# From group 2 on, the up products take x_hi and x_lo as 512 moving columns behind one w_hi tile

**Profile.** The page is one execution under the profiler, slowest core; times in us unless marked ns, Lnnn a source line. Parts: engine busy times, 40 slices in busy tenths (PEclk is TensorE's granted clock), DMA queues, the critical chain, the costliest instruction groups (busy, mean ns, idle before and its releaser), DMA issues.

```text
span 456.6 us, 10572 instructions
## 1 busy us (share of the span) xinstructions
PE 436.7 (96%) x3578; PEld 388.9 (85%) x3579; DVE 221.4 (48%) x554; ACT 175.3 (38%) x470; POOL 75.9 (17%) x81
## 2 busy tenths in 40 slices
PE   1799999999999999999999999999999999999994
PEld 1589899999999999999999998788887888877773
DVE  4879843473444244434225666752222222274762
ACT  4778624442433333334222543222222222453641
POOL 0313733330011000000000100211111111111111
PEclk9999999999999999999999999999999999999998
DMA  8999503611311031120015512481111010117400
GB/s 273 352 316 352 168 26 112 221 32 30 122 30 30 30 127 43 27 97 1 0 60 210 219 46 71 142 320 47 46 46 44 25 32 37 41 46 250 161 0 3
DMA packets 22483, 48.34 MB, mean 106 GB/s; under 512 B 3900, under 2 KB 8764, under 8 KB 22448
## 3 DMA queue, kind: packets, MB, share of 16 engines
q1 hardware_dynamic: 20048, 41.62, 26.9%
q0 software_dynamic: 2400, 6.24, 4.1%
HBM read 39.51 MB, written 9.96 MB: 108 GB/s over the span
## 4 chain that ended last, share of the span: by engine, by line
PE 91%; DVE 3%; issue 2%; ACT 2%; DVEq 1%; DMA 1%; POOL 0%; POOLq 0%; SPq 0%
PE bank L739 33%; PE pair L847 14%; PE bank L837 12%; PE bank L760 11%; PE pair L826 4%; PE bank L811 4%; PE pair L612 3%; PE bank L659 3%; PE bank L798 3%; PE bank L644 2%; PE pair L792 1%; DMA k_all<-k_all_dram 1%; DVE probs L1190 1%; ACT probs L960 1%; ACT w_hi L996 1%
## 5 line engine op out<-in xcount | busy, mean ns | idle before, releaser
L739 PE MATMUL bank<-x_hi,w_hi 128*128 128x256 f32 x432 | 125.5, 291 | 0.9 <-DVE x_lo L1214 0.3
L739 PE MATMUL bank<-x_lo,w_hi 128*128 128x256 f32 x432 | 121.9, 282 | 0.0
L739 PE MATMUL bank<-x_hi,w_lo 128*128 128x256 f32 x432 | 121.8, 282 | 0.0
L739 PEld LDWEIGHTS bank<-x_hi,w_hi 128*128 128x128 f32 x432 | 81.7, 189 | 3.8 <-issue 2.2
L739 PEld LDWEIGHTS bank<-x_hi,w_lo 128*128 128x128 f32 x432 | 81.7, 189 | 0.0
L739 PEld LDWEIGHTS bank<-x_lo,w_hi 128*128 128x128 f32 x432 | 81.5, 189 | 0.0
L1705 POOL TENSOR_TENSOR probs<-probs,rowinv 128x480 f32<-128x480 f32 x24 | 25.3, 1056 | 174.6 <-DVE rowinv L1209 174.6
L1431 DVE TENSOR_TENSOR u_lo<-bank,u_hi 128x512 fp32r<-128x512 f32 x28 | 19.3, 691 | 63.6 <-ACT u_hi L1063 63.6
L1746 POOL DMA_INDIRECT rows<-x_rows,index_next x16 | 16.7, 1041 | 174.6 <-DVE index_next L1436 121.4
L1067 ACT ACTIVATE up<-bank 128x512 f32<-128x512 f32 x28 | 16.8, 599 | 72.9 <-PE bank L837 56.1
L1258 DVE TENSOR_TENSOR h_m<-h_a,bank 128x256 f32<-128x256 f32 x36 | 15.1, 420 | 55.8 <-PE bank L739 46.4
(11 more groups left out here) (239 smaller groups left out, 792.6 us busy)
## 6 DMA issues: line engine op xcount, KB each, us to landing
e_raw<-experts_dram SPq DMA_DIRECT2D x24, 512.0 KB, 7.9
v_w<-v_dram SPq DMA_DIRECT2D x24, 192.0 KB, 2.9
w_raw<-ffn_w_dram SPq DMA_DIRECT2D x5, 768.0 KB, 10.7
k_all<-k_all_dram SPq DMA_DIRECT2D x8, 400.0 KB, 4.3
q_t<-q_dram SPq DMA_DIRECT2D x24, 128.0 KB, 3.5
x_rows<-y_rows SPq DMA_DIRECT2D x12, 256.0 KB, 2.9
out_dram<-y_rows SPq DMA_DIRECT2D x12, 256.0 KB, 2.9
v_nat<-v_nat_dram SPq DMA_DIRECT2D x3, 512.0 KB, 6.3
```

What stands on the lines that cost most here:

```text
L739: mm = pe.matmul(ring_of(gr, n)[:, 0:GT], w_parts[a][:, f, (w * KD + k) * P:(w * KD + k + 1) * P], x_parts[c][:, gr % XS, k, :], start=i = ...
```

**Timings so far.**

- Median time, 3 runs: 459.39 us
- Profiled execution, its own time: 458.44 us
- Its span in the trace: 456.6 us
- TensorE matmul busy (PE): 436.7 us, 96%
- Weight load busy (PEld), beside PE: 388.9 us, 85%
- VectorE busy (DVE): 221.4 us, 48%
- ScalarE busy (ACT): 175.3 us, 38%
- Share of PE in the chain that ended last: 91%
- of it the up products' line 739: 33%

**Task.**

```python
x = attention(q, k, v)                                  # 1536 x 512
h = np.maximum(np.maximum(x @ w1, x @ w2), x @ w3)      # 512 -> 768
x = h @ w_out                                           # 768 -> 512
# experts: each token with x @ w_skip > 0 goes to the expert of its largest gate logit
y = gate_w * (np.maximum(x @ w1[e], 0) @ w2[e]);  out = x + y
```

**Change tried.** In the units 0 to 16 of groups 2 to 6 (`gr >= 1`, `n < UPS - 1`), one matmul with a w_hi tile streams x_hi and x_lo, 2 x 256 columns, into the two halves of the bank; the product of w_lo and x_hi is added to the second half. ScalarE copies the second half to SBUF, VectorE adds the first half to it, and the maxima are then taken between SBUF tiles. The bank is free after VectorE's add. Unit 17 of each group and the whole of the first group stay as they were. ScalarE reads only one unit ahead of a step's exponentials and the others behind them, and a down unit waits for h_lo at the product that reads it.

```diff
+        HALVES_FROM = 1
+        def in_halves(gr, n):
+            return gr >= HALVES_FROM and n < UPS - 1
...
 # TensorE, bank_free
-                        pe.wait_ge(bank_read[n % 3], KF * gr + n // 3 + 1)
+                        f, w = n // 3, n % 3
+                        if w == 0:
+                            pe.wait_ge(h_a_done, KF * gr + f + 1)
+                        elif not in_halves(gr, n):
+                            pe.wait_ge((h_ab_done, h_done)[w - 1], KF * gr + f + 1)
+                        elif w == 1:
+                            pe.wait_ge(h_b_summed, nth_b(gr, f))
+                        else:
+                            pe.wait_ge(h_c_summed, nth_c(gr, f))
...
 # TensorE, up_unit
+                if in_halves(gr, n):
+                    both = ring_of(gr, n)[:, 0:2 * GT].rearrange("p (a n) -> p a n", a=2)
+                    for k in range(KD):
+                        at_k = slice((w * KD + k) * P, (w * KD + k + 1) * P)
+                        pe.matmul(both, w_hi[:, f, at_k], x_both[:, :, gr % XS, k, :], start=k == 0, stop=False)
+                        mm = pe.matmul(both[:, 1], w_lo[:, f, at_k], x_hi[:, gr % XS, k, :],
+                                       start=False, stop=k == KD - 1)
+                    mm.then_inc(unit_done, 1)
+                    return
...
 # TensorE, down_unit
-                        pe.wait_ge(h_lo_done, KF * gr + k + 1)
                     for a, c in MM3:
+                        if d == 0 and a == 1:
+                            pe.wait_ge(h_lo_done, KF * gr + k + 1)
...
 # ScalarE, step
-                for gr, n in ahead:
+                first = 1 if g >= 2 * PPB else len(ahead)
+                for gr, n in ahead[:first]:
                     unit(gr, n)
...
                     exps(g + 1)
+                for gr, n in ahead[first:]:
+                    unit(gr, n)
...
 # ScalarE, unit
+                if in_halves(gr, n):
+                    at_least(act, h_done if n % 3 == 2 else h_ab_done, KF * gr + f)
+                    act.wait_ge(unit_done, UNITS * gr + n + 1)
+                    act.copy((h_a, h_b, h_c)[n % 3][:], ring_of(gr, n)[:, GT:2 * GT]).then_inc(half_copied, 1)
...
 # VectorE
+            def sum_halves(gr, n, half):
+                dve.wait_ge(half_copied, nth_half(gr, n))
+                return dve.tensor_tensor(half[:], half[:], ring_of(gr, n)[:, 0:GT], ALU.add)
+
+            def unit_in_halves(gr, n):
+                f, w = n // 3, n % 3
+                if w == 0:
+                    sum_halves(gr, n, h_a).then_inc(h_a_done, 1)
+                if w == 1:
+                    sum_halves(gr, n, h_b).then_inc(h_b_summed, 1)
+                    dve.wait_ge(h_a_done, KF * gr + f + 1)
+                    dve.wait_ge(h_b_summed, nth_b(gr, f))
+                    at_least(dve, h_lo_done, KF * gr + max(f - 1, 0))
+                    dve.tensor_tensor(h_m[f % 2][:], h_a[:], h_b[:], ALU.max).then_inc(h_ab_done, 1)
+                if w == 2:
+                    sum_halves(gr, n, h_c).then_inc(h_c_summed, 1)
+                    dve.wait_ge(h_ab_done, KF * gr + f + 1)
+                    dve.wait_ge(h_c_summed, nth_c(gr, f))
+                    dve.tensor_tensor(h_m[f % 2][:], h_m[f % 2][:], h_c[:], ALU.max).then_inc(h_done, 1)
+                    if f >= 1:
+                        hidden_lo(gr, f - 1)
```

More of the change, by code:

```diff
@@ L143, in program @@
         at["top"] = at["block"] = ATTENTION + 4 * SET
-        x_hi = place("x_hi", [P, XS, KD, GT], F32R)
-        x_lo = place("x_lo", [P, XS, KD, GT], F32R)
+        x_both = place("x_both", [P, 2, XS, KD, GT], F32R)
+        x_hi, x_lo = x_both[:, 0], x_both[:, 1]
         h_hi = place("h_hi", [P, KF, GT], F32R)
@@ L158, in program @@
         h_a = place("h_a", [P, GT])
+        h_c = place("h_c", [P, GT])
         h_m = [place(f"h_m{i}", [P, GT]) for i in range(2)]
@@ L164, in program @@
         wo_t += [place(f"wo_t{i}", [P, FHALF]) for i in range(6, 2 * KD)]
+        at["h_b"] = at["top"]
         gate_part = place("gate_part", [P, FHALF])
+        h_b = place("h_b", [P, GT], F32, "h_b")
         EARLY_END = at["top"]
@@ L169, in program @@
         rows = place("rows", [P, DM])
-        gate_now = place("gate_now", [P, 1])
         index_now = place("index_now", [P, 1], I32)
@@ L179, in program @@
         lower8 = place("lower8", [P, NE, NE])
-        row1 = place("row1", [P, 1])
+        columns = place("columns", [P, 2 + EB])
+        row1, gate_now, a_slot_gate = columns[:, 0:1], columns[:, 1:2], columns[:, 2:2 + EB]
         place_of = place("place_of", [P, NT, 2])
@@ L228, in program @@
         a_slot_gate2 = place("a_slot_gate2", [P, EB], F32, "early_b")
-        a_slot_gate = place("a_slot_gate", [P, EB])
-        assert at["early_a"] <= EARLY_END and at["early_b"] <= R_LO + 4 * DM, at
+        assert at["early_a"] <= EARLY_END - 4 * FHALF and at["early_b"] <= R_LO + 4 * DM, at
         at["tables"] = TABLES
@@ L355, in program @@
         h_a_done, h_ab_done, h_done = sem("h_a_done"), sem("h_ab_done"), sem("h_done")
-        bank_read = (h_a_done, h_ab_done, h_done)
+        half_copied = sem("half_copied")
+        h_b_summed, h_c_summed = sem("h_b_summed"), sem("h_c_summed")
         h_hi_done, h_lo_done = sem("h_hi_done"), sem("h_lo_done")
@@ L436, in at_least, with nth_b, nth_c, nth_half @@
                 eng.wait_ge(s, n)
+        def in_halves(gr, n):
+            return gr >= HALVES_FROM and n < UPS - 1
         def ring_of(gr, n):
             return ps_ring[(UNITS * gr + n) % len(ps_ring)]
+        def nth_b(gr, f):
+            return KF * (gr - HALVES_FROM) + f + 1
+        def nth_c(gr, f):
+            return (KF - 1) * (gr - HALVES_FROM) + f + 1
+        def nth_half(gr, n):
+            return (UPS - 1) * (gr - HALVES_FROM) + n + 1
         HIGH_AT = {1: 4, 2: 5, 3: 6, 4: 7, 6: 8, 5: 9, 7: 10}
@@ L1033, in unit @@
                     gate_rows_high()
-                if n < UPS and n % 3 == 0:
+                if in_halves(gr, n):
+                    at_least(act, h_done if n % 3 == 2 else h_ab_done, KF * gr + f)
+                    act.wait_ge(unit_done, UNITS * gr + n + 1)
+                    act.copy((h_a, h_b, h_c)[n % 3][:], ring_of(gr, n)[:, GT:2 * GT]).then_inc(half_copied, 1)
+                elif n < UPS and n % 3 == 0:
                     at_least(act, h_ab_done, KF * gr + f)
@@ L1037, in unit @@
                     act.copy(h_a[:], ring_of(gr, n)[:, 0:GT]).then_inc(h_a_done, 1)
-                    if f >= 1:
-                        hidden_hi(gr, f - 1)
+                if n < UPS and n % 3 == 0 and f >= 1:
+                    hidden_hi(gr, f - 1)
                 if gr == 0 and n in HIGH_BEHIND:
@@ L1250, in step @@
                     early_choice()
+            def sum_halves(gr, n, half):
[18 more added lines that the diff above has]
+                        hidden_lo(gr, f - 1)
             def unit(gr, n):
                 f = n // 3
+                if in_halves(gr, n):
+                    unit_in_halves(gr, n)
+                    return
                 if n < UPS and n % 3 == 1:
```

**Estimate beforehand.** The prediction took TensorE to bound the kernel from the first feed-forward group to the last. It summed 459.4 - 3.4 (matmul form) + 0.6 (waits in the last group) = 456.4 us, range 454.4 to 459.8 us in 8 cases of 10.

**After the run.** About level: a run takes 0.29% more time than it did.

The changed kernel takes 460.03 us (median of 20 runs, 458.47 to 461.70) against 458.65 us for the kernel before (20 runs, 457.51 to 460.19). The ratio is 1.0029, with a 95% interval of 1.0017 to 1.0041: slower, by about 1.4 us.

The account below looks back on a forecast made before the run.

Parts of the forecast that it names:

- what bounds: First to last feed-forward group: TensorE bounds the kernel, its up products running back to back at 119 ns each.
- the direction of the form: Up units of five groups: one 512-column matmul, 228 ns, is cheaper than two of 256, 238 ns.
- the gain: 17 units of each of five groups: 340 pairs save 10 ns each, 3.4 us in all.
- 0.6 us for waits: Last group: the expert weights' splits and the routing share ScalarE and VectorE, so 0.6 us of waits is allowed.
- whether banks come free in time: Up units: a bank comes free after a copy and an add, about 0.8 us; three banks give near 2.8 us.
- 7.1 us of adds: VectorE, per group: 17 more adds at about 420 ns, off the path in some 40 us of TensorE time.
- The other side: Five groups: copies and adds queue, late banks cost about 1 us each, 461 us; slower was given 0.13.

**Why the prediction was wrong.**

Forecast were 456.4 us and a gain; measured were 460.03 us against 458.65 us, a loss of 0.3%, just above the range.

**The main cause.** At the end of group 2 TensorE waits 2.0 us in the first down unit for h_lo, the low part of the hidden values, which VectorE delivers late, and the clock falls to the 1.2 GHz level for 3.5 us, which costs 1.5 us more (22 products take 4.48 us, and 2.96 us where the clock stays full). From the last product before the wait plus its 0.12 us to the next is 2.2 us, so the event costs 2.2 + 1.5 = 3.7 us, against a gain of 2.4 us: 1.3 us lost, where the medians differ by 1.4 us. With the matmul form undone and the new readout (ScalarE's copy, VectorE's add) kept, the trace shows the same event (22 products in 4.47 us). With 1.2 us of VectorE's work (the routing's preparation) moved two steps later, and nothing else, the kernel took 457.13 us, faster than before by 0.4% (0.2 to 0.6%).

**Right: what bounds, and the direction of the form.** The up products ran back to back and a matmul of 512 columns (230 ns) costs less than two of 256 (2 x 119 ns). With the form undone and the new readout kept, the kernel took 462.42 us, 2.4 us more than the changed one; summed over the five groups in the two traces it is 2.5 us.

**Mis-sized: the gain.** The prediction took 228 ns for 512 columns from the expert stage and 2 x 119 ns for the pair, 10 ns saved and 3.4 us in all. Measured were 350 ns (230 and 120) for the 512 columns with their w_lo product, against 3 x 119 = 357 ns: 7 ns, 2.4 us. Two or three ns in the terms are a third of so small a difference; the sum went by it without a bound.

**The step that failed: 0.6 us for waits, placed in the last group.** The last group lost nothing (30.73 us against 31.23 us before); the wait came in group 2, for another tile, and cost 3.7 us. The prediction checked whether banks come free in time, which they do: the changed units' matmuls show 0.0 us of idle time before them. It did not follow the second consumer of the same engine's work, the first down unit, which needs h_lo of the last slices as soon as 14 products are issued. Nor did it look at VectorE step by step. It set 7.1 us of adds against a group of 40 us; in group 2, which also holds the key maxima and the routing's preparation, VectorE was busy 16.46 of 20 us between 80 and 100 us (12.19 us before), and it came to h_lo only behind all that its program puts ahead of it (busy 3.12 of the 3.25 us from 102.68 to 105.93 us). The busy share alone does not tell a late h_lo from a timely one: with the routing's preparation moved it was 17.09 of the same 20 us, and the wait shrank to 0.9 us. What stands ahead of h_lo tells them apart.

**The other side was seen, but spread wrongly.** The prediction named copies behind exponentials and adds behind routing, 1 us in each of five groups, 461 us. The mechanism is the one found: ScalarE's copy of h_a stood behind exponentials that the routing's preparation had delayed. But it costs TensorE much in one group only. With group 2 left as before and the four others changed, the kernel took 457.05 us, 0.5% faster than before (0.3 to 0.7%).

**Left out: the price of a gap.** The prediction counted a wait at its own length. This one cost about 1.7 times that (3.7 against 2.2 us), by the clock. A wait of 0.9 us at the same place, in the kernel with the routing's preparation moved, left the clock at full.

**Repaired.** With the routing's preparation moved two steps later and the last key maximum one step, the kernel took 456.43 us against 459.11 us, 0.7% faster (0.4 to 0.9%), near the gain that was forecast, by another kernel than the one that was forecast.

**What to carry to other kernels.**

When work moves from a full engine to engines with room, look at the room step by step and not by the average: find the step in which the receiving engine has its one-off work, and follow there, in the order of its program, every result that the full engine will ask for next, not only the buffers. Price a new gap on TensorE with the clock behind it: here a gap of 2.2 us cost 3.7 us, while a wait of 0.9 us cost no clock. Before dropping a change that loses a little, look for one place that loses all of it: moving five small instructions turned 0.3% slower into 0.4% faster.

**What the runs showed of the hardware that was not expected.**

A VectorE operation with both inputs in SBUF took longer while GpSimd ran. In the changed kernel the maximum that starts at 96.68 us took 1.12 us and the subtraction that makes h_lo, at 105.93 us, took 1.10 us, where such instructions take 0.42 us in the median; GpSimd ran beside each (timelines of VectorE and GpSimd):

```profile
96.16 0.42 DVE L1300 TENSOR_TENSOR h_b<-h_b,bank 128x256 f32<-128x256 f32 x1 [0.39 <-ACT h_b L1078]
96.68 1.12 DVE L1311 TENSOR_TENSOR h_m<-h_a,h_b 128x256 f32<-128x256 f32 x1
```

```profile
95.55 0.98 POOL L1776 TENSOR_TENSOR probs<-probs,rowinv 128x480 f32<-128x480 f32 x1 [6.48 <-DVE rowinv L1254]
96.50 1.02 POOL L1791 TENSOR_TENSOR vhalf<-v_all 128x384 f32<-128x384 f32 x1
...
105.77 0.98 POOL L1776 TENSOR_TENSOR probs<-probs,rowinv 128x480 f32<-128x480 f32 x1 [6.33 <-DVE rowinv L1254]
```

Both ended 0.28 us after GpSimd's instruction (97.80 after 97.52, 107.03 after 106.75), while the sum at 96.16 us, with one input in PSUM, took its 0.42 us beside the first GpSimd instruction. The Trainium skill ("SBUF — State Buffer", section "Who interferes with whom") says that a VectorE instruction with two SBUF inputs contends with a GpSimd instruction that reads SBUF; the trace agrees, with 1.1 us against 0.42 us. The change turned the maxima of its units from one PSUM and one SBUF input to two SBUF inputs, so it made them subject to this; what that alone cost was not tried. The h_lo subtraction had two SBUF inputs before as well, and its delay of about 0.7 us is a part of the 2.0 us wait. The maximum at 96.68 us, about 0.7 us longer than others too, ends at 97.80 us, and the routing's preparation starts right behind it at 97.85 us: the two delays, 1.4 us together, are as long as the work that was moved in the experiment. How much of the wait would be left without them is open; with the routing's preparation moved, the same maximum still took 1.12 us, and the wait was 0.9 us.

The clock also shows in the spread. Of the changed kernel's 20 executions the five with a mean granted clock of 0.997 or 0.998 took 458.5 to 459.4 us, the four with 0.989 or 0.990 took 460.8 to 461.7 us. Whether the wait or the stretch behind it differs between executions stays open: a low mean can come from elsewhere, as in the profiled execution of the kernel with the routing's preparation and the last key maximum moved, where the clock was 0.66 between 20 and 30 us, before the change acts.
